# Three transposed token tiles are issued one place earlier in a fused attention and feed-forward kernel

**Trace summary.** How to read it: one execution, slowest core, us unless ns; L and a number is a source line. 1 busy time by engine, 2 the same in 40 slices (tenths; PEclk the granted TensorE clock), 3 DMA queues, 4 the chain that set the end, 5 groups by cost and what they waited for, 6 DMA issues and landing times.

```text
span 423.4 us, 12369 instructions
## 1 busy us (share of the span) xinstructions
PE 401.1 (95%) x5260; PEld 373.4 (88%) x5260; DVE 224.3 (53%) x492; ACT 147.4 (35%) x328; POOL 127.2 (30%) x149
## 2 busy tenths in 40 slices
PE   3787789999999999999999999999999999999997
PEld 2676678999999999999999989989989988989896
DVE  2879779575867665657443444232347844312120
ACT  3243545543332433332424512322237622211111
POOL 3665767646443232323220521001016400000000
PEclk9997886999999999999999999999999999999999
DMA  6923542422202020200000200000052000010102
GB/s 195 320 90 106 172 139 70 135 87 73 71 4 70 3 70 3 67 32 2 3 2 3 75 2 0 0 2 2 4 220 42 34 0 0 20 37 22 37 20 93
DMA packets 26555, 24.60 MB, mean 58 GB/s; under 512 B 1666, under 2 KB 23426, under 8 KB 26500
## 3 DMA queue, kind: packets, MB, share of 16 engines
q1 hardware_dynamic: 26500, 23.80, 18.3%
HBM read 21.44 MB, written 2.36 MB: 56 GB/s over the span
## 4 chain that ended last, share of the span: by engine, by line
PE 91%; DVE 3%; issue 2%; POOL 2%; DMA 1%; ACT 0%; SPq 0%; DVEq 0%; POOLq 0%; ACTq 0%
PE odd_bank L1214 11%; PE odd_bank L1216 9%; PE odd_bank L1215 9%; PE low_bank L1133 7%; PE low_bank L1214 6%; PE low_bank L1216 6%; PE low_bank L1215 6%; PE high_bank L1214 4%; PE high_bank L1215 4%; PE high_bank L1216 4%; PE bank L1181 3%; PE bank L1216 3%; PE bank L1214 3%; PE bank L1215 3%; PE bank L1177 3%
## 5 line engine op out<-in xcount | busy, mean ns | idle before, releaser
L566 POOL TENSOR_TENSOR kin<-kin,wtot 128x256 f32<-128x256 f32 x60 | 47.8, 802 | 66.4 <-PE low_bank L1133 61.2
L1133 PEld LDWEIGHTS low_bank<-rin,kin 64*64 64x64 f32 x1728 | 31.3, 142 | 17.4 <-issue 6.1
L1133 PE MATMUL low_bank<-rin,kin 64*64 64x32 f32 x1728 | 35.7, 227 | 11.1 <-DVE rin L831 5.4
L831 DVE TENSOR_TENSOR rin<-rin,wtot 128x256 f32<-128x256 f32 x60 | 37.1, 623 | 12.8 <-PE low_bank L1133 11.4
L961 DVE SCALAR_TENSOR_TENSOR h10l<-odd_bank,h10h 128x384 fp32r<-128x384 f32 x24 | 13.4, 558 | 41.5 <-ACT h10h L705 41.5
L583 POOL TENSOR_TENSOR vrstd<-vmv,half 128x1 f32<-128x1 f32 x12 | 7.7, 644 | 71.5 <-DVE vmv L1046 71.5
L564 POOL TENSOR_TENSOR kin<-kin,win 128x256 f32<-128x256 f32 x12 | 12.7, 1062 | 49.3 <-PE low_bank L1133 45.7
L873 DVE COPY_PREDICATED near<-msk,low_bank 128x256 f32<-128x256 int32 x54 | 27.0, 552 | 0.0
L705 ACT ACTIVATE h11h<-odd_bank 128x384 fp32r<-128x384 f32 x16 | 7.9, 492 | 47.7 <-PE odd_bank L1216 47.7
L1214 PE MATMUL odd_bank<-xnT0h,ffw 128*128 128x384 f32 x66 | 24.4, 369 | 0.0
L1215 PE MATMUL odd_bank<-xnT0l,ffw 128*128 128x384 f32 x66 | 22.1, 336 | 0.0
(11 more groups left out here) (252 smaller groups left out, 1157.5 us busy)
## 6 DMA issues: line engine op xcount, KB each, us to landing
kin<-in_kT SPq DMA_DIRECT2D x12, 256.0 KB, 3.3
rin<-in_rT SPq DMA_DIRECT2D x12, 256.0 KB, 4.7
win<-in_wT SPq DMA_DIRECT2D x12, 256.0 KB, 5.8
early_stage<-in_w SPq DMA_DIRECT2D x8, 384.0 KB, 5.3
vin<-in_v SPq DMA_DIRECT2D x12, 192.0 KB, 3.6
out<-ob SPq DMA_DIRECT2D x12, 192.0 KB, 1.9
stage<-in_w SPq DMA_DIRECT2D x4, 384.0 KB, 5.6
stage<-in_w_in SPq DMA_DIRECT2D x4, 384.0 KB, 3.5
```

What stands on the lines that cost most here:

```text
L566: last = gp.tensor_tensor(k, k, wr[:, :, :, None].to_broadcast([P, NPR, m, c]), ALU.mult)
L831: last = ve.tensor_tensor(r, r, wl[:, :, :, None].to_broadcast([P, NPR, m, c]), ALU.mult)
L1133: mm = te.matmul(dst[s0:s0 + Q, NPR * e + a, :], kin[i % 4][lo:hi, a, s0:s0 + Q], r[:, :, 1, :], start=True, stop=True)
```

**Starting point.**

| what | value |
|---|---|
| time, median of 3 | 425.17 us (424.36 to 427.43) |
| profiled execution: its time, its span | 425.17 us, 423.4 us |
| PE busy (matmul) | 401.1 us, 95% of the span |
| DVE busy | 224.3 us, 53% |
| ACT busy | 147.4 us, 35% |
| POOL busy | 127.2 us, 30% |
| granted TensorE clock, mean of the span | 0.976 of full speed |
| chain of waits that ended last | PE 91%, DVE 3%, issue 2%, POOL 2%, DMA 1% |

**Computes.**

```python
def reference(**kwargs):
    attn_out = _attn_ref(r, k, v, w, u)          # a recurrence over 768 tokens, 8 heads of 48
    x = attn_out.transpose(0, 2, 1, 3).reshape(B, S, H * D)      # 1536 tokens x 384
    x = _moe_ref(x, g_ln, w_ch1, w_ch2)
    return _moe2_ref(x, w_in, w_spatial, b_spatial, w_out)

def _moe_ref(x, g_ln, w_ch1, w_ch2):
    xn = (x - mu) / np.sqrt(var + 1e-06) * g_ln
    ch = np.maximum(xn @ w_ch1, 0.0) @ w_ch2     # 384 -> 1536 -> 384
    return x + ch

def _moe2_ref(x, w_in, w_spatial, b_spatial, w_out):
    h = np.maximum(x @ w_in, 0.0)                # 384 -> 1024
    u, v = (h[..., :512], h[..., 512:])
    v_n = (v - mu) / np.sqrt(var + 1e-06)
    v_s = np.einsum('ts,bsd->btd', w_spatial, v_n) + b_spatial[None, :, None]
    return (u * v_s) @ w_out
```

**Change tried.** In the stretch after the scan, m counts the feed-forward steps from 0. Group 0's three X2T stood behind steps 0, 2 and 3, with the last XT behind step 1; they now stand behind 0, 1 and 2, so that XT of tile 11 and X2T of tile 1 come one right behind the other. Groups 1 and 2 keep their places (7 to 9 and 12 to 14) in a shorter notation. At the end of the stretch the last group's three X2T stood behind the second, third and fourth U of group 2; they now stand behind the first, second and third.

```diff
                 if m == 1:
                     yield "XT", NG - 1, TG - 1
-                for g, at_x2t, at_v, at_u in ((0, (0, 2, 3), 5, 6), (1, (7, 8, 9), 10, 11), (2, (12, 13, 14), 15, None)):
-                    if m in at_x2t:
-                        yield "X2T", g, at_x2t.index(m)
+                for g, at_x2t, at_v, at_u in ((0, 0, 5, 6), (1, 7, 10, 11), (2, 12, 15, None)):
+                    if at_x2t <= m < at_x2t + TG:
+                        yield "X2T", g, m - at_x2t
                     if m == at_v:
                         for tt in range(TG):
                             yield "V", g, tt
@@
             for d in range(ND):
                 yield "U", NG - 2, d
-                if d:
-                    yield "X2T", NG - 1, d - 1
+                if d < TG:
+                    yield "X2T", NG - 1, d
             for tt in range(TG):
                 yield "V", NG - 1, tt
```

**Estimate beforehand.** It took TensorE to bound the kernel in the changed stretch, with no slack behind the new waits: 1.8 + 0.6 + 0.1 = 2.5 us, and 425.2 + 2.5 = 427.7 us, range 425.6 to 429.6 us.

**Outcome.** The edit cost 0.99% of the run time.

| | before | changed |
|---|---|---|
| time, median of 11 | 425.17 us (424.36 to 427.49) | 429.78 us (428.14 to 432.5) |
| ratio to before | 1 | 1.0099, interval 1.0073 to 1.0127 |
| profiled execution: its time, its span | 425.17 us, 423.4 us | 432.5 us, 430.7 us |

The changed kernel is slower by 1%: 4.2 us by the ratio (0.0099 x 425.17), between 3.1 and 5.4 us by its interval. The profiled execution is the slowest of the eleven, so its span must not be read as the cost of the change; it has to be taken apart first.

The account below looks back on a forecast made before the run.

Parts of the forecast that it names:

- within 1%: Whole kernel: time within 1% of before, chance 0.88; faster by over 1% 0.02, slower by over 1% 0.10.
- The first wait: Step 1: X2T follows XT into the same bank; TensorE stands until VectorE's low parts end, 1.8 us.
- The second wait: First U of group 2: the last group's first X2T waits for VectorE's add to tile 9 of x, 0.6 us.
- some hundredths for each signal: Signals, beside both new waits of TensorE: 0.1 us in the sum.
- the strongest way to clearly slower: New gap brings one 10.6 us slice to 6 tenths clock: 4.2 us more, 431.9 us; over 1% slower, chance 0.10.

**Why the prediction was right, and where its sizes were low.**

The prediction was 427.7 us, in a range of 425.6 to 429.6, and "within 1%" as the likeliest. The ratio gives 4.2 us over 425.17, 429.4 us, inside the range and on the edge of 1%; the raw median of 429.78 us lies just above it.

**The main cause.** TensorE stands at two places where it did not stand before: 1.97 us at a transpose that follows another into the same PSUM bank, and 0.70 us at a transpose whose input VectorE has not finished. With the overlap of matmuls that each wait takes away, they cost 3.1 us. With both waits taken out and TensorE's order left as changed, the part of the kernel behind the unchanged scan takes 186.8 us, as before, against 189.9 us with them, and the ratio of the times falls from 1.0099 and 1.0077 (two measurements) to 1.0009.

**The first wait, said to be 1.8 us.** It was worked out from the end of XT's transposes to the end of VectorE's three low parts. Measured: 1.97 us of idle time, and 2.2 us with group 0 moved alone. The mechanism was right: put into another bank, the second transpose started 0.33 us behind the first, and no time was lost there. The Trainium skill, "PSUM — Partial Sum Buffer", section "PSUM bank collisions raise a hardware error", has the rule to guard PSUM with semaphores by bank and quadrant, or more simply by bank; this kernel does it with one semaphore that is raised only when the second eviction is done, and the trace prices it at 0.89 us on ScalarE and 0.87 us on VectorE, one after the other.

**The second wait, said to be 0.6 us.** Measured: 0.70 us of idle time and 0.9 us with the last group moved alone. Its cause too was as said: with VectorE's adds moved ahead of the normalisation of V the wait was gone. It is too small for the times: with the last group alone the ratio was 0.9997, interval 0.9967 to 1.0027; only the trace shows it.

**The step that was low: "some hundredths for each signal".** The prediction allowed 0.1 us beside the two differences of ends and starts. The idle times were 0.27 us longer than the two differences together (2.67 against 2.4): from the end of VectorE's work to the start of the transpose 0.14 us passed at the first wait and 0.10 us at the second. And the cost was 0.4 us more than the idle times (3.1 against 2.67); for that the sum had no term. The rows show where it goes. Without a wait, a matmul starts 0.16 us before the row of the one ahead of it ends: rows of 0.33 us start 0.17 us apart, and X2T in another bank started 0.33 us behind XT, whose row lasts 0.49 us. Counted from end to start, as the prediction did, a wait leaves these 0.16 us out, twice. The three transposes behind a wait also take 0.52 and 0.55 us instead of 0.49. Together that is 2.67 + 0.32 + 0.09 = 3.08 us, the 3.1 measured. So 2.5 us should have been 3.1.

**The clock, held as the strongest way to clearly slower.** It was put at 4.2 us for one slice at 6 tenths, and was read from early slices in which TensorE was said to be 7 or 8 tenths busy; the slice at 6 tenths itself was 9 tenths busy, behind slices of 7, 7 and 8. It does happen behind this wait, but shorter and not always: in one of two traces of the changed kernel the granted clock fell from 2.4 to 1.2 GHz at the end of the 1.97 us, matmuls started 0.32 instead of 0.17 us apart for one block, and 1.6 us more were lost. In the other trace of the changed kernel, with group 0 moved alone, and with a still longer standstill of 1.97 and 1.25 us, it did not fall.

**What is open.** 4.2 us in the first measurement and 3.3 us in the second (0.0077 x 426.51) against 3.1 us of the waits. The waits alone are a ratio of 1.0073; that is the lower end of the first interval (1.0073 to 1.0127) and well inside the second (1.0048 to 1.0106). A drop of the clock in some executions would add a part of 1.6 us. The rest would be the scatter of the first 90 us: over eight traces of kernels that issue the same instructions up to there, XT of tile 11 started anywhere between 235.56 and 240.94 us, and for the changed kernel itself once at 240.82 and once at 235.84; and from a transpose near 90 us to XT all eight took 146.93 or 146.94 us, so the scatter lies ahead of that. That this explains the difference of the two measurements is argued, not shown.

**What to carry to other kernels.**

When two engines empty a PSUM bank one after the other, the price of writing it again at once is the sum of both evictions (0.89 + 0.87 us here, and 0.2 us of signals); put that much other TensorE work between the two writes, or give the second another bank. Moving work earlier pays only if somebody waits for it; here nobody did, and the only thing the earlier place could do was to meet an input or a bank that was not ready. And if the scatter of a long part that both kernels share is larger than the effect (5.4 us against 3.1 here), measure from a milestone behind that part to the end: it gave 2.2, 0.9 and 0.0 us where the ratios could hardly tell them apart.

**What the runs showed of the hardware.**

A standstill of 2 us after more than 140 us of full work was enough, once, to bring TensorE's granted clock to its lower level for a few microseconds, and three times it was not. The first 90 us of this kernel, with the clock granted at 0.85 to 0.91 in the mean, scatter by 5.4 us from one execution to the next. The mean clock alone does not order them: three traces at 0.89 reached XT at 236.59, 238.12 and 239.97 us. From 90 to 230 us no trace showed a granted clock under 1.00, and the same stretch of work took the same time within 0.01 us in all eight. Matmuls of 384 columns that wait for nothing start 0.17 us apart while each row lasts 0.33 us, so a wait on TensorE costs 0.16 us more than the idle time in its row.
